# Attention scores in two matmul passes a head instead of three, with q's halves copied to the other rows by DMA

## The edit

The 128 rows of the moving tile now hold, for one head, k's high half in one row half and k's low half in the other (`kS`). The stationary tile `qD` holds the same 64 rows of q twice, once for each row half. Pass 0 multiplies q's high half with both halves of k, pass 1 q's low half with both. ScalarE and VectorE write q's halves into one row half, and two DMA transfers a tile (`double_q`, each 64 rows of 4 KB) copy them to the other. No zeros are written to q's tiles any more. k's high half is copied by ScalarE in every tile, in two instructions; its low half is subtracted on VectorE in two instructions, which write into the other row half, two steps after the turning instead of one in the first stage. GpSimd copies the older keys with one pair of copies of doubled width instead of two pairs.

```diff
+            qD = sb("qD", [P, 2, 2, 2, PAIRS, P], F32R, at=scratch)
+            kS = sb("kS", [P, 2, PAIRS, 2, W], F32R, at=scratch)
...
+            def double_q(n):
+                sp.wait_ge(qT_ready, n + 1)
+                for a in range(2):
+                    here, there = slice(a * D, (a + 1) * D), slice((1 - a) * D, (2 - a) * D)
+                    sp.dma_start(qD[there, n % 2, a].bitcast(F32), qD[here, n % 2, a].bitcast(F32)).then_inc(q_doubled, 16)
...
+            double_q(0)
...
+                    g = turned_at.get(("q", n), 0)
+                    if u == unit_at(g + 2):
+                        double_q(n)
...
-            zero_q(0)
...
-            zero_q(1)
...
-                for kT in (kT_hi, kT_lo):
-                    new, old = kT[:, n % 2], kT[:, (n + 1) % 2]
+                new, old = kS[:, n % 2].rearrange("p b a c -> p (b a) c"), kS[:, (n + 1) % 2].rearrange("p b a c -> p (b a) c")
...
+                    pe.wait_ge(q_doubled, 32 * (n + 1))
...
-                    mm = three(pe, ps[:, s_bank(g), a * w:(a + 1) * w], qT_hi[:, n % 2, pair, a, :],
-                               qT_lo[:, n % 2, pair, a, :], kT_hi[:, n % 2, pair, W - w:W],
-                               kT_lo[:, n % 2, pair, W - w:W], True, True)
+                    for half in range(2):
+                        mm = pe.matmul(ps[:, s_bank(g), a * w:(a + 1) * w], qD[:, n % 2, a, half, pair, :],
+                                       kS[:, n % 2, pair, a, W - w:W], start=half == 0, stop=half == 1)
...
+            def copy_k(n, bank):
+                act.wait_ge(k_turned, n + 1)
+                for a in range(2):
+                    rows = slice(a * D, (a + 1) * D)
+                    c = nc.scalar.copy(kS[rows, n % 2, :, a, P:W],
+                                       ps[rows, bank, :].rearrange("p (b c) -> p b c", b=PAIRS))
+                c.then_inc(k_hi_ready, 1)
...
-            def copy_k(n, bank):
-                dve.wait_ge(k_turned, n + 1)
-                turned = ps[:, bank, :].rearrange("p (b c) -> p b c", b=PAIRS)
-                if n:
-                    V.tensor_copy(kT_hi[:, n % 2, :, P:W], turned).then_inc(k_hi_ready, 1)
-                dve.wait_ge(k_hi_ready, n + 1)
-                V.tensor_tensor(kT_lo[:, n % 2, :, P:W], turned, kT_hi[:, n % 2, :, P:W].bitcast(F32), ALU.subtract
-                                ).then_inc(kT_ready, 1)
+            def copy_k_lo(n, bank):
+                dve.wait_ge(k_hi_ready, n + 1)
+                for a in range(2):
+                    here, there = slice(a * D, (a + 1) * D), slice((1 - a) * D, (2 - a) * D)
+                    c = V.tensor_tensor(kS[there, n % 2, :, a, P:W],
+                                        ps[here, bank, :].rearrange("p (b c) -> p b c", b=PAIRS),
+                                        kS[here, n % 2, :, a, P:W].bitcast(F32), ALU.subtract)
+                c.then_inc(kT_ready, 1)
...
-                return 0 if e < 2 else 2 if extra_of(e)[0] == "q" or extra_of(e)[0] == "x" and e < ALONE - 2 else 1
+                return 0 if e < 2 else 2 if extra_of(e)[0] in "qk" or extra_of(e)[0] == "x" and e < ALONE - 2 else 1
```

More of the change, by code:

```diff
@@ L201, in build @@
         k_loaded = sem("k_loaded")
-        q_zeroed = sem("q_zeroed")
+        q_doubled = sem("q_doubled")
         v_loaded = [sem(f"v_loaded{i}") for i in range(3)]
@@ L462, in _ @@
                                     pattern=[[-1, W]], channel_multiplier=1).then_inc(iotas_ready, 1)
[L464 to L468, removed]
             def penalties(table, dist):
@@ L516, in window @@
                     pool.wait_ge(k_window, n - 1)
-                for kT in (kT_hi, kT_lo):
-                    new, old = kT[:, n % 2], kT[:, (n + 1) % 2]
[L519 to L523, removed]
+                new, old = kS[:, n % 2].rearrange("p b a c -> p (b a) c"), kS[:, (n + 1) % 2].rearrange("p b a c -> p (b a) c")
+                if i:
+                    at = P if i == 1 else 0
+                    nc.gpsimd.tensor_copy(new[:, :, 0:GLOB], old[:, :, at:at + GLOB])
+                copy = nc.gpsimd.tensor_copy(new[:, :, GLOB:P], old[:, :, P + GLOB:W])
                 copy.then_inc(k_window, 1)
@@ L891, in copy_q @@
                 act.wait_ge(q_turned, n + 1)
-                if n < 2:
-                    act.wait_ge(q_zeroed, n + 1)
                 for a in range(2):
                     rows = slice(a * D, (a + 1) * D)
-                    c = nc.scalar.activation(qT_hi[rows, n % 2, :, a, :],
+                    c = nc.scalar.activation(qD[rows, n % 2, a, 0],
                                              ps[rows, bank, :].rearrange("p (b c) -> p b c", b=PAIRS),
@@ L910, in extra @@
                     copy_q(n, e_bank(g))
+                elif kind == "k":
+                    copy_k(n, e_bank(g))
                 elif kind == "x":
@@ L976, in _ @@
             copy_q(0, e_bank(0))
-            act.wait_ge(k_turned, 1)
-            nc.scalar.copy(kT_hi[:, 0, :, P:W], ps[:, T_BANK, :].rearrange("p (b c) -> p b c", b=PAIRS)
-                           ).then_inc(k_hi_ready, 1)
+            copy_k(0, T_BANK)
             with act.If(outside_window(act)):
@@ L1166, in copy_q_lo @@
                     rows = slice(a * D, (a + 1) * D)
-                    c = V.scalar_tensor_tensor(qT_lo[rows, n % 2, :, a, :],
+                    c = V.scalar_tensor_tensor(qD[rows, n % 2, a, 1],
                                                ps[rows, bank, :].rearrange("p (b c) -> p b c", b=PAIRS),
-                                               -1.0 / D ** 0.5, qT_hi[rows, n % 2, :, a, :].bitcast(F32),
+                                               -1.0 / D ** 0.5, qD[rows, n % 2, a, 0].bitcast(F32),
                                                ALU.mult, ALU.subtract)
                 c.then_inc(qT_ready, 1)
-            def copy_k(n, bank):
-                dve.wait_ge(k_turned, n + 1)
-                turned = ps[:, bank, :].rearrange("p (b c) -> p b c", b=PAIRS)
-                if n:
-                    V.tensor_copy(kT_hi[:, n % 2, :, P:W], turned).then_inc(k_hi_ready, 1)
-                dve.wait_ge(k_hi_ready, n + 1)
-                V.tensor_tensor(kT_lo[:, n % 2, :, P:W], turned, kT_hi[:, n % 2, :, P:W].bitcast(F32), ALU.subtract
-                                ).then_inc(kT_ready, 1)
+            def copy_k_lo(n, bank):
+                dve.wait_ge(k_hi_ready, n + 1)
+                for a in range(2):
[4 more added lines that the diff above has]
+                c.then_inc(kT_ready, 1)
             def finish_tile(n):
@@ L1229, in extra @@
                 elif kind == "k":
-                    copy_k(n, e_bank(g))
+                    copy_k_lo(n, e_bank(g))
                 elif kind == "x":
@@ L1261, in delay @@
             def delay(e):
-                return 0 if e < 2 else 2 if extra_of(e)[0] == "q" or extra_of(e)[0] == "x" and e < ALONE - 2 else 1
+                return 0 if e < 2 else 2 if extra_of(e)[0] in "qk" or extra_of(e)[0] == "x" and e < ALONE - 2 else 1
             copy_q_lo(0, e_bank(0))
-            copy_k(0, T_BANK)
+            copy_k_lo(0, T_BANK)
             outside = outside_window(dve)
```

## What the kernel has to compute

```python
scores = scale * np.matmul(q, k.transpose(0, 1, 3, 2))
bias = -slopes[:, None, None] * dist[None, :, :]
scores = np.where(keep, scores + bias[None, :, :, :], -1000000000.0)
a = np.exp(scores - np.max(scores, axis=-1, keepdims=True))
a = a / (np.sum(a, axis=-1, keepdims=True) + 1e-09)
x = np.matmul(a, v)                              # then heads side by side: [2, 768, 512]
xn = (x - mu) / np.sqrt(var + 1e-06) * g_ln      # first block
x = x + np.maximum(xn @ w_ch1, 0.0) @ w_ch2
h = np.maximum(xt @ w_tok1, 0.0) @ w_tok2        # second block: tokens, then channels
u = x + h.transpose(0, 2, 1)
return u + np.maximum(u @ w_ch1, 0.0) @ w_ch2    # with its own weights
```

## Where the time went without the edit

| | us |
|---|---|
| median of 3 runs | 637.14 (635.31 to 637.21) |
| profiled execution, its own time | 638.45 |
| its span | 636.7 |
| TensorE busy | 619.4 (97%) |
| ScalarE busy | 236.8 (37%) |
| VectorE busy | 224.2 (35%) |
| GpSimd busy | 195.2 (31%) |
| a q load of 256 KB, issue to landing (median of 12) | 3.1 |

### One profiled run, no edit

The page is one execution under the profiler, slowest core; times in us unless marked ns, Lnnn a source line. Parts: engine busy times, 40 slices in busy tenths (PEclk is TensorE's granted clock), DMA queues, the critical chain, the costliest instruction groups (busy, mean ns, idle before and its releaser), DMA issues.

```text
span 636.7 us, 8561 instructions
## 1 busy us (share of the span) xinstructions
PE 619.4 (97%) x3168; PEld 523.3 (82%) x3168; DVE 224.2 (35%) x515; ACT 236.8 (37%) x524; POOL 195.2 (31%) x212
## 2 busy tenths in 40 slices
PE   4999999999999999999999999999999999999997
PEld 3988788888888888888888888788888888888886
DVE  3489635243435443423331111863122212221112
ACT  3577564544444644443454445511111111111110
POOL 7445234343434343333667777400000000000000
PEclk9999999999999999999999999999999999999999
DMA  5544333342323242222545455100000100010001
GB/s 133 127 119 95 106 87 99 84 116 82 100 83 100 82 107 61 77 71 68 142 142 146 143 139 147 51 0 1 1 0 1 66 0 0 0 66 1 1 0 66
DMA packets 81590, 46.38 MB, mean 73 GB/s; under 512 B 39953, under 2 KB 72209, under 8 KB 81553
## 3 DMA queue, kind: packets, MB, share of 16 engines
q1 hardware_dynamic: 81264, 45.89, 26.1%
q10 hardware_dynamic: 288, 0.00, 0.0%
HBM read 42.73 MB, written 3.15 MB: 72 GB/s over the span
## 4 chain that ended last, share of the span: by engine, by line
PE 90%; DVE 4%; issue 2%; DMA 1%; ACT 1%; POOL 1%; ACTq 0%; DVEq 0%
PE ps L566 27%; PE ps L568 27%; PE ps L567 27%; PE ps L658 4%; PE ps L636 3%; DVE probs L1157 1%; PE ps L576 1%; PE ps L785 1%; PE ps L582 1%; PE ps L588 1%; DMA limits<-in_n_local 1%; POOL w_lo_a L504 1%; DVE qT_lo L1167 1%; DMA stage<-in_moe_w_ch 0%; ACT probs L921 0%
## 5 line engine op out<-in xcount | busy, mean ns | idle before, releaser
L504 POOL TENSOR_TENSOR w_lo_a<-stage,w_hi_a 128x512 fp32r<-128x512 f32 x94 | 121.8, 1317 | 168.5 <-ACT w_hi_a L887 167.8
L566 PE MATMUL ps<-xT_hi,w_hi_a 128*128 128x512 f32 (+1 forms) x240 | 96.6, 403 | 0.9 <-DVE xT_lo L1221 0.5
L566 PE MATMUL ps<-w_hi_a,hT_hi 128*128 128x512 f32 x232 | 94.0, 405 | 0.0
L568 PE MATMUL ps<-xT_hi,w_lo_a 128*128 128x512 f32 (+1 forms) x240 | 93.9, 391 | 0.0
L567 PE MATMUL ps<-xT_lo,w_hi_a 128*128 128x512 f32 (+1 forms) x240 | 93.4, 389 | 0.0
L568 PE MATMUL ps<-w_hi_a,hT_lo 128*128 128x512 f32 x232 | 90.8, 391 | 0.0
L567 PE MATMUL ps<-w_lo_a,hT_hi 128*128 128x512 f32 x232 | 90.7, 391 | 0.0
L1025 ACT ACTIVATE hT_hi<-ps 128x512 fp32r<-128x512 f32 x36 | 21.5, 598 | 170.2 <-PE ps L568 170.2
L1328 DVE SCALAR_TENSOR_TENSOR hT_lo<-ps,hT_hi 128x512 fp32r<-128x512 f32 x36 | 24.9, 691 | 149.4 <-ACT hT_hi L1025 149.4
L1236 DVE SCALAR_TENSOR_TENSOR hT_lo<-ps,hT_hi 128x512 fp32r<-128x512 f32 x48 | 33.2, 691 | 120.8 <-ACT hT_hi L957 120.8
L957 ACT ACTIVATE hT_hi<-ps 128x512 fp32r<-128x512 f32 x48 | 28.7, 598 | 113.0 <-PE ps L568 113.0
(11 more groups left out here) (105 smaller groups left out, 987.0 us busy)
## 6 DMA issues: line engine op xcount, KB each, us to landing
stage<-in_moe_w_ch SPq DMA_DIRECT2D x120, 256.0 KB, 2.9
q_raw<-in_q SPq DMA_DIRECT2D x12, 256.0 KB, 3.1
k_raw<-in_k SPq DMA_DIRECT2D x12, 256.0 KB, 3.1
vt<-in_v SPq DMA_DIRECT2D x12, 256.0 KB, 3.3
out<-x SPq DMA_DIRECT2D x12, 256.0 KB, 2.1
stage<-in_moe_w_tok SPq DMA_DIRECT2D x6, 256.0 KB, 2.8
gain<-in_moe_g_ln SPq DMA_DIRECT2D x1, 256.0 KB, 5.0
limits<-in_n_global ACTq DMA_DIRECT2D x1, 1.0 KB, 3.3
```

The costliest lines, as they stand in the source:

```text
L504: nc.gpsimd.tensor_tensor(w_lo(u), stage[:, u % 3, :], w_hi(u).bitcast(F32), ALU.subtract).then_inc(split, 1)
L566: pe.matmul(dst, a_hi, b_hi, start=first, stop=False)
L568: return pe.matmul(dst, a_lo, b_hi, start=False, stop=last)
```

## Expected

Behind the attention start TensorE was taken to bound the kernel; between 16 and 60 us TensorE, VectorE and ScalarE take turns. Terms: -6.5 - 3 + 3 + 3.5 + 4 = +1 us, giving 638.0 us, range 633.5 to 642.5.

## On the chip

The edit cost 2.0% of the run time.

The changed kernel took 649.8 us (649.18 to 650.7, 4 runs) against 637.17 us: ratio 1.0196, 95% interval 1.0182 to 1.0209, or 12.6 us slower. Its profiled execution, the slowest of the four, took 650.7 us, with a span of 648.9 us, 12.2 us longer than before.

What follows compares the result with a forecast made beforehand.

Steps and rivals of the forecast that it cites:

- the copies were counted as exposed at the first two tiles alone, +6.5 us (3 and 3.5): At the start, q's two DMA copies delay the first score, +3 us, and tile 1's score, +3.5 us.
- the 4 us taken for a pair of transfers: Two DMA copies of q, 512 KB, before a tile's first score: estimated at 4 us, from 3.1 us for a 256 KB load.
- The gain of 6.5 us in the mixed stage: 28 steps in the mixed stage each lose two score matmuls of 0.12 us: about 6.5 us comes off.
- the copies are hidden there: In the mixed stage q is turned three rounds ahead, so its copies by DMA are hidden.
- The gain of 3 us counted in the stage without MLP work: 20 steps of the lone attention drop score matmuls: at most 4.8 us, counted as 3 us for the chain through VectorE and ScalarE.
- The 4 us counted for k's later low half: At four tile boundaries the next tile's first score waits for k's low half, made one step later: 1 us each, +4 us.
- The way to a slower kernel that the prediction named, 643 us: Transfers take 6 us behind loads sharing the queue; ScalarE, with 1.2 us more a tile, limits the lone stage: 643 us.

## Looking back

### Why the prediction was wrong

It forecast 638.0 us, no change that can be told apart; the kernel became 12.6 us slower, 649.8 us against 637.17.

**The main cause.** Each tile's first score must now wait until q has been turned, split by ScalarE and VectorE and copied by DMA to the other 64 rows, and in the stage without MLP work TensorE has too little else to do meanwhile: it stood idle for the copies of tiles 0, 1 and 2, 16.0 us in all (of the 7.0 us at tile 0 some 4.0 had been there before, spent on k's low half). Taking the copies out, with the waits for them, and keeping the rest of the change gave 637.71 us: the copies cost 12.1 us. Other runs part this sum, to about a microsecond. With SyncE's wait for q put back in the queue, and still no copies, the kernel took 639.16 us, 1.45 us more. With copies that ran in their places, but into rows that nobody read or waited for, it took 642.2 us, 3.0 us more again, with q loads late behind them. The remaining 7.6 us came only when TensorE waited for the copies too.

**The step that failed: the copies were counted as exposed at the first two tiles alone, +6.5 us (3 and 3.5); they cost 12.1.** Held against the kernel without copies, the first score of tile 0 began 2.7 us later (14.89 against 12.20), that of tile 1 7.1 us later (30.31 against 23.17), that of tile 2 8.6 us later (44.38 against 35.79), and the first hidden round 12.9 us later (86.48 against 73.56). So up to tile 1 the sum was about right, as was the 4 us taken for a pair of transfers: 3.83 and 3.71 us on the chain. The first score moved from 11.38 to 14.89 us, +3.5 against +3 forecast, but 0.8 us of that is there without copies too. What followed tile 1, 5.8 us in this trace, was put at nothing. Three things were seen there; the runs don't give each its share.
- Tile 2 waited for its copies too, 2.85 us. The turning of its q stands behind tile 1's first score in TensorE's order, so a late tile 1 makes tile 2 late as well.
- The copies hold up the queue in which the next q loads stand. Two of those came late, 3.2 and 2.1 us of idle time. Putting the loads ahead of the copies removed these waits and left the median at 649.76 us, since waits for k's low half took their place. So this is a part of the stall, and not its root.
- The granted clock was lower around the stalls: 0.58 in the 8 us around the 6.12 us stall and 0.58 again from 56 to 64 us. After the stall that ended at 57.50, the next five groups (a turning, scores, probabilities, values, scores) took 5.35 us; at the pace of full rounds (0.45, 0.47, 0.44, 0.84 and 0.47) they take 2.67 us. In the execution profiled that one stall thus cost 2.7 us more than its idle time. The kernel with the loads first had neither this stall nor this slow stretch and was no faster, so this isn't shown to be a part of the 12.1 us. The Trainium skill's page "TensorE: Matmul & The Clock Gate", section "What's actually happening", says that the throttled state is the default and that activity releases it. This trace agrees with that behind the stalls, with the 0.58 above.

**The gain of 6.5 us in the mixed stage was forecast a little too large: 5.25 us measured.** From the first hidden round to the first token matmul it took 328.79 us before and 323.54 after. Three rounds in four became 0.25 us shorter (8.00 to 7.75 us, for one), as forecast from the steps of 0.12 us (28 x 2 x 0.12 is 6.7 us rather than the 6.5 put down); the fourth, the one that turns nothing, went only from 7.60 to 7.55. To the end of the span 4.5 us are left. That the copies are hidden there was right: without them the stage takes the same 323.54 us. The Trainium skill's page "DMA: Bandwidth & Descriptors", section "Rules for kernel authors", advises to issue a transfer early and wait late, so that its fixed setup cost overlaps with compute. The trace agrees in both stages: nothing is lost where q is turned three rounds ahead, and 12.1 us where it isn't.

**The gain of 3 us counted in the stage without MLP work did not come.** Without the copies that stage should have been shorter or, with the 4 us counted for k's halves, about 1 us longer; it ended at 73.56 us instead of 69.77, 3.8 us longer. TensorE's busy time there (41.82 of 44 us between 16 and 60 us) looks full, but on the chain its pieces make up 27.0 of the 58.4 us from the first score to the first hidden round. With fewer score matmuls they fell to 23.4 us, and ScalarE's rose from 4.2 to 13.7. The prediction had seen that the chain is handed from engine to engine, but counted the matmuls saved there at more than half their price.

**The 4 us counted for k's later low half were wrong in their reason.** The forecast was that each next tile's first score would wait for it, as VectorE makes it one step later. Making it one step earlier again, as before the change, left the kernel with copies at 651.37 us and made the one without copies slower, 640.82 us against 637.71. The earlier step halved TensorE's waits for k before turning q (3.9 to 2.0 us) and lengthened those for ScalarE's exponentials (4.3 to 7.9 us). So the added work on k costs something without the copies, but not by its place in VectorE's order, and that the 3.8 us lie near the 4 forecast is chance. Whether it is ScalarE's two copies a tile (each about 0.58 us, where one served the first tile and none the others) stays open: that they stand in the way of the exponentials agrees with the waits and with ScalarE's part of the chain, but was not tried alone.

**The way to a slower kernel that the prediction named, 643 us, was not the one taken.** It had the transfers at 6 us, and they took 3.7 to 4.2; it had ScalarE as the limit of the stage without MLP work, which is the cause left open above and belongs to the 3.8 us, not to the 12.1.

Sum by the traces: 3.8 us later without copies, 12.9 us more with them, 4.5 us gained behind: +12.2 us, the difference of the two spans.

### What to carry to other kernels

Before a transfer is put into a chain, follow the chain through the start of the kernel and its shortest pipeline, not through the steady stage: a copy that is free three rounds ahead made the first score 2.7 us later at the first tile and another 4.4 us at the second, where it was made and used at once, and the next tiles' inputs stood behind it. Where a saving lies in a stage whose chain passes from engine to engine, count it at nothing until the chain, and not the busy time, shows that engine full there. And if a stall is added to TensorE, look at the pace of the matmuls after it as well.

### What the runs showed of the hardware

- ScalarE and VectorE take as long for 64 rows as for 128: a copy of 64 x 512 elements took 0.58 us and one of 128 x 512 had taken 0.585; a subtraction took 0.69 us in either shape. Halving the rows of an operation and doing it twice doubles its cost.
- VectorE's subtraction reads k in one row half and writes the other at the same 0.69 us. So VectorE can move rows between the halves in an operation that it does anyway, at no extra time; whether writing q's halves twice in this way beats the DMA copies was not tried.
- A pair of SBUF-to-SBUF copies of 64 rows x 4 KB took 3.7 to 4.2 us on the chain in the stage without MLP work. Behind them the q loads took a median of 4.6 us from issue to landing, 3.1 us before.
- The granted clock of a stretch doesn't tell everything: a stretch for which the trace holds no clock record reads 1.00. In the kernel before, the first record lies about 28.5 us behind the start. Ahead of it the score matmuls of 256 columns stepped 0.21 us, behind it 0.12 us, while the stretch from 16 to 60 us shows 1.00. The step from one start to the next is the safer reading.

```profile
22.47 0.42 PE L568 MATMUL ps<-kT_hi,qT_lo 128*128 128x256 f32 x1
22.69 0.41 PE L566 MATMUL ps<-kT_hi,qT_hi 128*128 128x256 f32 x1
...
28.95 0.28 PE L567 MATMUL ps<-kT_lo,qT_hi 128*128 128x256 f32 x1
29.07 0.28 PE L568 MATMUL ps<-kT_hi,qT_lo 128*128 128x256 f32 x1
```
